# Forming the weight-block sums of an ELU layer on GpSimd and not on VectorE

**Profile.** The page is one execution under the profiler, slowest core; times in us unless marked ns, Lnnn a source line. Parts: engine busy times, 40 slices in busy tenths (PEclk is TensorE's granted clock), DMA queues, the critical chain, the costliest instruction groups (busy, mean ns, idle before and its releaser), DMA issues.

```text
span 810.9 us, 10341 instructions
## 1 busy us (share of the span) xinstructions
PE 733.6 (90%) x3565; PEld 643.3 (79%) x3565; DVE 513.0 (63%) x793; ACT 451.6 (56%) x903; POOL 359.3 (44%) x299
## 2 busy tenths in 40 slices
PE   6899999999998999999999988887789887788898
PEld 5689999999987888888888877776777776677776
DVE  6768898898888542222222267788777378777621
ACT  3588998998999722121213355554555454555532
POOL 5477888888888811111001502343223433223221
PEclk8899999999999999999999998999889998999999
DMA  6736636646630201120002031111303332211133
GB/s 138 159 86 138 146 83 135 133 99 135 159 74 1 78 1 39 40 63 2 1 1 65 1 117 52 53 53 53 100 29 120 117 101 69 88 52 27 52 104 118
DMA packets 72604, 62.48 MB, mean 77 GB/s; under 512 B 29016, under 2 KB 60456, under 8 KB 72552
## 3 DMA queue, kind: packets, MB, share of 16 engines
q1 hardware_dynamic: 70696, 61.42, 29.2%
q10 hardware_dynamic: 1856, 0.40, 0.3%
HBM read 39.86 MB, written 3.15 MB: 53 GB/s over the span
## 4 chain that ended last, share of the span: by engine, by line
PE 46%; DVE 21%; ACT 19%; issue 8%; POOL 3%; DMA 2%; SPq 1%; ACTq 0%; DVEq 0%; POOLq 0%
PE banks L783 8%; PE banks L785 8%; PE banks L784 8%; ACT probs L398 5%; DVE in_raw L1251 4%; ACT p_hi L399 4%; DVE g_sb L1267 3%; DVE in_raw L1250 3%; PE banks L1404 2%; PE banks L692 2%; PE banks L1405 2%; PE banks L1406 2%; ACT sums L1110 2%; DVE in_raw L1253 2%; PE banks L663 2%
## 5 line engine op out<-in xcount | busy, mean ns | idle before, releaser
L332 POOL TENSOR_TENSOR p_lo<-probs,p_hi 128x384 fp32r<-128x384 f32 x192 | 198.2, 1051 | 54.5 <-ACT p_hi L399 53.9
L534 DVE TENSOR_REDUCE half_max<-banks 128x1 f32<-128x384 f32 x192 | 99.7, 547 | 29.4 <-PE banks L663 28.5
L398 ACT ACTIVATE probs<-banks 128x384 f32<-128x384 f32 x192 | 95.0, 495 | 28.1 <-PE banks L678 21.8
L1037 POOL TENSOR_TENSOR in_al<-in_raw,in_ah 128x768 fp32r<-128x768 f32 x16 | 30.0, 1873 | 149.3 <-ACT in_ah L1097 149.3
L399 ACT ACTIVATE p_hi<-banks 128x384 fp32r<-128x384 f32 x192 | 95.1, 495 | 0.0
L783 PE MATMUL banks<-xh,wh 128*128 128x512 f32 x216 | 84.3, 390 | 0.2 <-DVE total L605 0.2
L784 PE MATMUL banks<-xl,wh 128*128 128x512 f32 x216 | 84.2, 390 | 0.0
L785 PE MATMUL banks<-xh,wl 128*128 128x512 f32 x216 | 84.2, 390 | 0.0
L783 PE MATMUL banks<-mix_hi,in_ah 128*128 128x384 f32 x96 | 41.3, 430 | 46.9 <-DVE sums L1329 44.5
L1030 POOL TENSOR_TENSOR wl<-raw,wh 128x1536 fp32r<-128x1536 f32 (+1 forms) x8 | 21.5, 2682 | 139.2 <-ACT wh L1065 139.2
L1110 ACT ACTIVATE sums<-sums 128x384 f32<-128x384 f32 x48 | 25.2, 525 | 102.5 <-DVE sums L1329 74.2
(11 more groups left out here) (164 smaller groups left out, 2007.8 us busy)
## 6 DMA issues: line engine op xcount, KB each, us to landing
out_raw<-in_moe_w_out SPq DMA_DIRECT2D x60, 256.0 KB, 2.8
operands<-wh SPq DMA_DIRECT2D x36, 384.0 KB, 7.0
in_raw<-in_moe_w_in SPq DMA_DIRECT2D x32, 256.0 KB, 3.9
raw<-in_moe_w SPq DMA_DIRECT2D x18, 256.0 KB, 3.5
wl<-wh SPq DMA_DIRECT2D x9, 384.0 KB, 6.8
v_raw<-in_v SPq DMA_DIRECT2D x16, 192.0 KB, 2.5
out_dram<-out_sb SPq DMA_DIRECT2D x12, 256.0 KB, 2.1
q_raw<-in_q SPq DMA_DIRECT2D x15, 192.0 KB, 3.5
```

What stands on the lines that cost most here:

```text
L332: pool.tensor_tensor(p_lo[:, at, :], probs[:, step % RING, :], p_hi[:, at, :].bitcast(FP32), ALU.subtract).then_inc(pl_done, 1)
L398: act.activation(probs[:, step % RING, :], scores, ACT.Exp, scale=SCALE)
L534: dve.tensor_reduce(half_max[:, m % 2, n // 2, n % 2:n % 2 + 1], bank[:, 0:HALF], AX.X, ALU.max).then_inc(mx_read, 1)
```

**Old kernel.**

| | before |
|---|---|
| time, median of 3 runs (lowest to highest) | 812.77 us (812.49 to 816.34) |
| the profiled execution: its time, its span | 812.73 us, 810.9 us |
| busy: PE, PEld | 733.6 us (90%), 643.3 us (79%) |
| busy: VectorE, ScalarE, GpSimd | 513.0 us (63%), 451.6 us (56%), 359.3 us (44%) |
| mean granted clock of TensorE | 0.964 |
| chain that ended last: PE, DVE, ACT, POOL | 46%, 21%, 19%, 3% |

**Reference program.**

```python
def _moe2_ref(x, w_in, w_out):        # x 1536x512, w_in 512x2048, w_out 2048x512
    h = x @ w_in
    alpha = 1.0
    g = np.where(h > 0.0, h, alpha * (np.exp(np.minimum(h, 0.0)) - 1.0))
    return (g @ w_out).astype(np.float32)
```

**Patch.**

`in_sums`, with the same four operations and the same semaphores, goes from VectorE's program to GpSimd's. The sums of groups 0 and 1 stand there behind two low parts of the layer before, those of group q + 2 behind the low parts of group q.

```diff
@@ -1030,6 +1030,18 @@
                 pool.tensor_tensor(wl[:, j, at:at + cols], raw[:, j, at:at + cols],
                                    wh[:, j, at:at + cols].bitcast(FP32), ALU.subtract).then_inc(w_ready, 1)
 
+            def in_sums(q):
+
+                pool.wait_ge(in_loaded[q % 2], 32 * (q // 2 + 1))
+                a = [in_raw[q % 2][:, i, :] for i in range(8)]
+                a21, a22, a11, a12, s4, s1, s2, s3 = a
+                pool.tensor_tensor(s1, a21, a22, ALU.add).then_inc(in_sum, 1)
+                pool.tensor_tensor(s3, a11, a21, ALU.subtract).then_inc(in_sum, 1)
+                pool.wait_ge(in_sum, 4 * q + 1)
+                pool.tensor_tensor(s2, s1, a11, ALU.subtract).then_inc(in_sum, 1)
+                pool.wait_ge(in_sum, 4 * q + 3)
+                pool.tensor_tensor(s4, a12, s2, ALU.subtract).then_inc(in_sum, 1)
+
             def in_low(q):
 
                 for i, (a, b) in enumerate(((1, 4), (4, 8))):
@@ -1047,6 +1059,9 @@
                 split_lo(m + 1, m % 2, 0, EXPERTS * DM)
             for m in range(KD):
                 split_lo(W2_AT + m + 1, 0, m % 2 * F1, F1)
+                if m == 1:
+                    in_sums(0)
+                    in_sums(1)
             in_low(0)
             in_low(1)
             for p in range(B):
@@ -1055,6 +1070,8 @@
                     if g and q + 1 < B * GROUPS:
                         in_low(q + 1)
                     out_low(p * STEPS_R + 2 * g)
+                    if q + 2 < B * GROUPS:
+                        in_sums(q + 2)
                 for r in range(2 * GROUPS, STEPS_R, 2):
                     out_low(p * STEPS_R + r)
                     if p == 0 and r == 2 * GROUPS + 8:
@@ -1242,18 +1259,6 @@
                 dve.tensor_tensor(mix_lo[:, idx, k0:k1, :], src, mix_hi[:, idx, k0:k1, :].bitcast(FP32),
                                   ALU.subtract).then_inc(mix_lo_done, 1)
 
-            def in_sums(q):
-
-                dve.wait_ge(in_loaded[q % 2], 32 * (q // 2 + 1))
-                a = [in_raw[q % 2][:, i, :] for i in range(8)]
-                a21, a22, a11, a12, s4, s1, s2, s3 = a
-                dve.tensor_tensor(s1, a21, a22, ALU.add).then_inc(in_sum, 1)
-                dve.tensor_tensor(s3, a11, a21, ALU.subtract).then_inc(in_sum, 1)
-                dve.wait_ge(in_sum, 4 * q + 1)
-                dve.tensor_tensor(s2, s1, a11, ALU.subtract).then_inc(in_sum, 1)
-                dve.wait_ge(in_sum, 4 * q + 3)
-                dve.tensor_tensor(s4, a12, s2, ALU.subtract).then_inc(in_sum, 1)
-
             def out_low(r):
 
                 dve.wait_ge(out_hi, r + 1)
@@ -1299,8 +1304,6 @@
                 dve.tensor_tensor(hl[:, m, cols], e2[:, u % 2, :], hh[:, m, cols].bitcast(FP32), ALU.subtract
                                   ).then_inc(hl_done, 1)
 
-            in_sums(0)
-            in_sums(1)
             dve.wait_ge(y_done, 2 * CHUNKS + 2)
             mix(0, 0, 1, 0, 0, 3)
             mix(0, 1, 2, MIXES, 0, 1)
@@ -1320,8 +1323,6 @@
                         g_low(4 * q - 1, g1h[:, 1, :], g1l[:, 1, :])
                     dve.wait_ge(p6_ready, q + 1)
                     dve.tensor_tensor(six, xzy(q, 2), first, ALU.add).then_inc(p6_done, 1)
-                    if q + 2 < B * GROUPS:
-                        in_sums(q + 2)
                     out_low(p * STEPS_R + 2 * g + 1)
                     elu(4 * q, xzy(q, 0))
                     dve.wait_ge(p7_ready, q + 1)
```

**After the run.** New time over old: 0.968, so faster.

The changed kernel takes 788.58 us (median of 4 runs, 787.21 to 790.58), the kernel before 814.55 us beside it (4 runs, 812.49 to 816.34): a ratio of 0.968, 95% interval 0.965 to 0.972, about 26 us less. The profiled executions have spans of 786.3 us and 810.9 us, 24.6 us apart.

What follows compares the result with a forecast made beforehand. The prediction took the ELU layer's chain of waits through VectorE, whose four sums mostly wait for GpSimd, as the bound: 813 - 29 (14 groups, 2.06 us each) + 7 (new waits) is about 790 us, range 777 to 804.

Steps and rivals of the forecast that it cites:

- VectorE does not move up by the whole 6.3 us: In each ELU group, VectorE's out_l waits until in_sl ends at 547.94; TensorE goes on 2.06 us sooner.
- TensorE's next product behind c22: TensorE, idle for 3.33 us, goes on at 551.67; predicted at about 549.6 with the change, 2.06 us sooner.
- GpSimd's longer work costs one wait: GpSimd busy some 4 us longer behind in_sl; VectorE's later low parts and ELUs wait about 0.5 us a group, 7 us.
- A sum costs GpSimd about 0.62 us: Each sum behind GpSimd's out_l, estimated by in_al: about 0.62 us, 2.5 us a group, off the path.
- 14 groups gain: The 14 groups with sums in the loop each gain 2.06 us, 29 us in all.
- 29 less 7: 29 us gained over 14 groups by TensorE going on sooner, against 7 us of VectorE's waits for GpSimd.
- The way to the other side: Every VectorE operation behind out_l waits for GpSimd: five waits of 0.6 us, 3 us a group, about 826 us; slower 0.05.

**Why the prediction was right.**

The forecast was 790 us (777 to 804) and faster; 788.58 us was measured, against 814.55 us for the kernel before. The main cause: in the kernel before, VectorE formed the four sums of a group while GpSimd formed its low parts, and each engine let the other in only between two operations: the first three sums of a group ended 0.27, 0.29 and 0.28 us after GpSimd's first, second and third operation. The four sums held VectorE for 6.3 us of a 16.94 us group, of which 4 × 0.42 = 1.7 us was work. Moving them took that meeting off the path, and the group fell to 15.08 us. That it was the meeting and not the work is shown by a kernel that left the sums on VectorE but placed them where GpSimd is idle: 788.55 us, with the sums at a median of 0.42 us each. In that kernel the two groups whose sums had stayed beside GpSimd's low parts won 0.13 us and nothing.

In what follows `six` and c22 are two sums of block products that VectorE forms in each group, out_l is a low part of a block of w_out, in_sl the second of GpSimd's low parts of a group, and g1l a low part of an ELU tile.

- *VectorE does not move up by the whole 6.3 us, since its own low part out_l will wait for GpSimd's in_sl; 2.06 us a group.* Right, a little small: c22 came 2.43 us sooner after the group's sum `six` (5.40 us, before 7.83 us). Out_l took 2.77 us instead of 0.68 us, and ended 0.56 us after in_sl did. The 0.37 us more are the 0.24 us by which in_sl itself ended sooner after `six` (4.46 us against 4.70 us), since no sum of VectorE came in between any more, and the rest at out_l's end. The prediction took TensorE's next product behind c22 as its mark. The path goes from c22 through ScalarE's next ELU step instead, and TensorE's speed behind c22 did not count: the stretch from c22 to the next `six` took 9.11 us at a mean granted clock of 0.81 (the kernel before) and 9.11 us at 1.00 (the changed kernel without the loop's sums).
- *GpSimd's longer work costs one wait of about 0.5 us a group, 7 us in all.* Right: the stretch from c22 to the next `six` grew from 9.11 to 9.68 us, as g1l met one of the sums (1.05 us instead of 0.56 us). With the loop's sums left out altogether the stretch was 9.11 us again and the kernel took 781.19 us, 7.4 us less.
- *A sum costs GpSimd about 0.62 us, off the path.* Measured 0.73 us undisturbed, up to 1.07 us when VectorE comes in between. Too small, without consequence of its own: GpSimd's share of the chain is 3%, as before.
- *14 groups gain.* 13 did; their gains add up to 24.4 us of the 24.6 us by which the profiled span became shorter (810.9 to 786.3 us). The eighth group, the last of the first half of the tokens, won 0.46 us only: c22 came 2.39 us sooner there too, but what stands between it and the next `six`, most of it products with w_out, took 1.93 us longer; why stays open. The prediction's terms make a gain of 22 us (29 less 7). That is too small by the 0.37 us a group and too large by this group, which in part cancel, so that some of the closeness of 790 us is luck.
- *The way to the other side: every operation of VectorE behind out_l waits, those that read PSUM too.* It did not come. The ELU and c22, with one operand in PSUM and one in SBUF, took 0.54 and 0.55 us in the middle of a GpSimd operation of 1.75 us. Only operations with both inputs in SBUF were stretched: VectorE's 96 sums and ELU steps of this layer with an operand in PSUM take 0.54 to 0.56 us each, in this kernel as in the other four.

That last line is what the Trainium skill states on the page "SBUF — State Buffer", section "Who interferes with whom": a VectorE instruction with two SBUF inputs contends with a GpSimd instruction that reads SBUF, and one with at most one SBUF input, outside the two-port modes, does not. The traces agree, with 2.77 us against 0.54 and 0.55 us in one group. The section "SBUF: two separate sides" of that page of the Trainium skill says that the loser blocks for the whole instruction; the ends of in_sl (540.47) and out_l (541.03) fit that.

The rest of the 6.3 us is not free for the taking: with VectorE's out_l moved behind c22, that sum came 1.75 us sooner still, but three later VectorE operations then met GpSimd's out_l and sums for longer (1.40, 1.11 and 1.09 us, undisturbed 0.56 us), 1.45 us of it went again, and the kernel took 784.12 us.

**What to carry to other kernels.**

An operation whose minimum is 0.42 us and whose median is 2.62 us, at the same shape, was here waiting inside its record: look for what the other engine does in the same microseconds before counting it as work. Two engines that get in each other's way are best placed in each other's idle stretches; the engine that did the work then mattered little here (788.55 us on VectorE, 788.58 us on GpSimd). And before a wait is taken away, see what it keeps apart: the engine that comes sooner may meet the same partner at its next operations.

**What the runs showed of the hardware that was not expected.**

GpSimd's and VectorE's operations go in turns where both have more to do. In the kernel before one VectorE sum ended just behind each of GpSimd's three operations. In the kernel that had out_l behind c22, GpSimd's sums took 1.06, 1.05, 0.73 and 0.93 us in one group, where 0.73 us is their undisturbed time, so a VectorE operation delays GpSimd too.

And in the kernel before TensorE, after waiting 3.33 us for c22, ran at a granted clock of 0.50 from 552.4 to 555.2, the 1.2 GHz level, with matmuls of 128x384 at 0.52 us, and at 1.00 (2.4 GHz) and 0.34 us again from 556 on. From c22 to the next `six` the mean clock is 0.81 in each of the first seven groups of the kernel before and 1.00 in each of the changed kernel. In two of the seven groups of the changed kernel it fell at another place: in the group shown TensorE waited 1.33 us before 534.82 and 0.60 us before 536.71, and ran at 0.50 from 537 to 539. Over the seven groups the mean is 0.97, before 0.90. All this lay off the path. In the kernel before, the two products made at the low clock were done by about 555.3, and their readers came at 556.80 (VectorE) and 558.37 (ScalarE), each straight behind earlier work of its own; without the loop's sums the same stretch took the same 9.11 us at a clock of 1.00. In the changed kernel the two groups with a low clock took 15.08 us each, the four next to them 15.06 to 15.08 us.
